# Decay powers spread by TensorE instead of by DMA, and low parts of the last products made row by row

## What was changed

There are four edits. The powers for the queries (`q_pow`) no longer come from DRAM: a small matrix that selects heads is a new input, six float32 matmuls after the first step of the start spread the row of powers over the partitions into PSUM, and VectorE copies them to `q_pow` and to a new `k_pow`, which GpSimd uses for the keys in place of a column of `decay`. The first segments have 16, 10 and 12 products where they had 20, 8 and 10. The eight loads of the stored w3 product are issued after tile 3 of the last weight sets and not after tile 5. And in each of the last four gate steps the high and low parts of all of T2, T3, T4 and B22 of one row are made, where only T2's were made there and the rest after the gates.

```diff
-SEGMENTS = [20, 8, 10, 10, 10, 6]
+SEGMENTS = [16, 10, 12, 10, 10, 6]
+POW_COPY_AFTER = 6
...
-SPLIT_G = {name: i for i, name in enumerate([(t, r) for t in (T1, T2, T3, T4, B22) for r in range(ROWS)])}
-SPLIT_AHEAD = [[(T4, 0), (T4, 1)], [(T4, 2), (T4, 3)], [(B22, 0), (B22, 1)], [(B22, 2), (B22, 3)]]
+SPLIT_G = {name: i for i, name in enumerate([(T1, r) for r in range(ROWS)] +
+                                            [(t, r) for r in range(ROWS) for t in (T2, T3, T4, B22)])}
...
+        k_pow = sb("k_pow", [P, H, 1])
+        selector = g[0:H, 0, :].rearrange("h (a m) -> h a m", a=PAIRS)
...
+        q_spread = acc[:, 2, 0:PAIRS * BLOCK].rearrange("p (a i) -> p a i", a=PAIRS)
+        k_spread = acc[:, 3, 0:H]
...
@@ block.sync
-            for hh in range(2):
-                of_head = bass.AP(pow_dram, 2 * BLOCK * hh + BLOCK, [[0, D], [4 * BLOCK, PAIRS], [1, BLOCK]])
-                sp.dma_start(q_pow[half(hh), :, 0, :], of_head).then_inc(q_pow_loaded, 16)
...
-                if ORDER[w] == ("again", 5):
+                if ORDER[w] == ("again", 3):
                     wait_then_step(g1_ready, F2)
                     for f in range(F2):
                         sp.dma_start(raw34(f), w34_dram.ap()[f]).then_inc(raw34_loaded, 16)
@@ block.gpsimd
-                nc.gpsimd.tensor_tensor(keys, keys, decay[:, :, BLOCK - 1:BLOCK].to_broadcast([P, H, D]), ALU.mult).then_inc(k_decayed, 1)
+                nc.gpsimd.tensor_tensor(keys, keys, k_pow[:, :, :].to_broadcast([P, H, D]), ALU.mult).then_inc(k_decayed, 1)
...
-                    pool.wait_ge(q_pow_loaded, 32)
+                    pool.wait_ge(q_pow_copied, 1)
...
-            pool.wait_ge(decay_loaded, 32)
+            pool.wait_ge(k_pow_copied, 1)
@@ block.scalar
+            act.dma_start(selector, head_selector).then_inc(selector_loaded, 16)
...
-                right_hi(T1 if f < ROWS else T2, f % ROWS)
-            for row in range(ROWS):
-                right_hi(T3, row)
+                for t in [T1] if f < ROWS else [T2, T3, T4, B22]:
+                    right_hi(t, f % ROWS)
...
-            for t in (T4, B22):
-                for row in range(ROWS):
-                    right_hi(t, row)
@@ block.vector
-            for w in range(len(EARLY_34)):
+            for w in range(POW_COPY_AFTER):
+                weight_lo(w)
+            dve.wait_ge(pow_spread, 1)
+            nc.vector.tensor_copy(k_pow[:, :, :], k_spread.rearrange("p (h o) -> p h o", o=1)).then_inc(k_pow_copied, 1)
+            nc.vector.tensor_copy(q_pow[:, :, 0, :], q_spread).then_inc(q_pow_copied, 1)
+            for w in range(POW_COPY_AFTER, len(EARLY_34)):
                 weight_lo(w)
...
                 for t in [T1] if f < ROWS else [T3, T2, T4]:
                     make_right(t, f % ROWS)
-                right_lo(T1 if f < ROWS else T2, f % ROWS)
+                for t in [T1] if f < ROWS else [T2, T3, T4, B22]:
+                    right_lo(t, f % ROWS)
                 for _ in range(SPLIT_SUMS34.get(f, 0)):
                     sums34_lo(j)
                     j += 1
...
-            for row in range(ROWS):
-                right_lo(T3, row)
             for d in range(2):
-                for name in SPLIT_AHEAD[d]:
-                    right_lo(*name)
                 dve.wait_ge(pair_ready, 2 + d + 1)
...
             for d in range(2):
-                for name in SPLIT_AHEAD[2 + d]:
-                    right_lo(*name)
                 dve.wait_ge(pair_ready, 4 + d + 1)
@@ block.tensor
                 pe.wait_ge(q_and_k_loaded[PLACES[c]], loads_of(c))
-                if c > 0:
+                if c == 0:
+                    pe.wait_ge(k_pow_copied, 1)
+                else:
...
+            pe.wait_ge(selector_loaded, 16)
+            pe.wait_ge(pow_chain, POW_STEPS)
+            for p in range(PAIRS):
+                nc.tensor.matmul(q_spread[:, p, :], selector[:, p, :], pow_row[:, BLOCK:2 * BLOCK], start=True, stop=True)
+            for b in range(2):
+                last = nc.tensor.matmul(k_spread[half(b), :], pow_row[:, BLOCK - 1:2 * BLOCK - 1], selector[:, :, 0:P:D],
+                                        start=True, stop=True, skip_group_check=True)
+            last.then_inc(pow_spread, 1)
             w34_products(HALF, first_product(1))
             score(0)
```

More of the change, by code:

```diff
@@ L234, with build @@
 COPY_BEFORE = [("w3", K34 + RING34 - 1), ("out", W_OUT_AHEAD)]
-def build(nc, attn, lam, weights, outT):
+def build(nc, attn, lam, head_selector, weights, outT):
     with ExitStack() as ctx:
@@ L455, in build @@
         pow_stored = sem("pow_stored")
+        selector_loaded = sem("selector_loaded")
         decay_loaded = sem("decay_loaded")
-        q_pow_loaded = sem("q_pow_loaded")
+        pow_spread = sem("pow_spread")
+        k_pow_copied = sem("k_pow_copied")
+        q_pow_copied = sem("q_pow_copied")
         q_and_k_loaded = [sem(f"q_and_k_loaded{i}") for i in range(len(places))]
@@ L1166, in _ @@
             dve.wait_ge(decay_loaded, 32)
-            dve.wait_ge(q_pow_loaded, 32)
             w = len(EARLY_34)
@@ L1835 @@
         "lam": np.ascontiguousarray(np.asarray(lam).reshape(H, 1)),
+        "head_selector": np.ascontiguousarray(np.repeat(np.eye(H, dtype=np.float32), D, axis=1).reshape(H, PAIRS, P)),
         "weights": np.ascontiguousarray(np.concatenate([w3_t, w_last, by_hidden(w_in), moe_w_out.reshape(F1, P, TOK), w12])),
```

## The program it belongs to

```python
# q, k, v: (2, 8, 768, 64), block = 64; rel = i - j inside a block
Dmask = np.where(rel >= 0, lam[:, None, None] ** rel[None, :, :], 0.0)
lam_pow = lam[:, None, None] ** (pos[None, :, None] + 1)      # for the queries
rev_pow = lam[:, None, None] ** (block - 1 - pos[None, :, None])  # for the keys
for b in range(nb):
    intra = np.einsum('bhic,bhjc->bhij', qb, kb) * Dmask[None]
    intra = np.einsum('bhij,bhjd->bhid', intra, vb)
    inter = np.einsum('bhid,bhde->bhie', qb * lam_pow[None], kv_state)
    out[:, :, sl] = intra + inter
    kv_state = lam_block * kv_state + np.einsum('bhsd,bhse->bhde', kb * rev_pow[None], vb)
# x = out as (1536, 512)
h = x @ w_in;  x = np.maximum(0.01 * h, h) @ w_out      # 512 -> 2048 -> 512
return ((x @ w1) * (x @ w2) @ w3) @ w_out2              # 512 -> 1024 -> 1024 -> 512
```

## Where the time went without the edit

| | before |
|---|---|
| time, median of 3 | 514.28 us (514.07 to 516.25) |
| profiled execution | 514.28 us, span 512.4 us |
| TensorE busy | 506.2 us (99%) |
| VectorE busy | 354.9 us (69%) |
| ScalarE busy | 200.7 us (39%) |
| GpSimd busy | 94.4 us (18%) |
| granted TensorE clock (share of full speed) | 1.0 |

### Its profile

The page is one execution under the profiler, slowest core; times in us unless marked ns, Lnnn a source line. Parts: engine busy times, 40 slices in busy tenths (PEclk is TensorE's granted clock), DMA queues, the critical chain, the costliest instruction groups (busy, mean ns, idle before and its releaser), DMA issues.

```text
span 512.4 us, 9101 instructions
## 1 busy us (share of the span) xinstructions
PE 506.2 (99%) x3568; PEld 417.8 (82%) x3568; DVE 354.9 (69%) x537; ACT 200.7 (39%) x356; POOL 94.4 (18%) x101
## 2 busy tenths in 40 slices
PE   8999999999999999999999999999999999999997
PEld 7878888788888888888888888888888888888885
DVE  4667456658686877776764777597777755878962
ACT  5354243343556534333311446443333214473520
POOL 2213123111122211333300020323333300000000
PEclk9999999999999999999999999999999999999999
DMA  8998582544121111111010020212221115240012
GB/s 291 328 396 314 156 299 87 159 147 116 52 81 45 42 41 42 42 42 40 3 41 0 22 83 22 84 49 90 71 76 63 43 43 204 87 161 0 23 40 102
DMA packets 27193, 51.57 MB, mean 101 GB/s; under 512 B 4360, under 2 KB 4624, under 8 KB 27152
## 3 DMA queue, kind: packets, MB, share of 16 engines
q1 hardware_dynamic: 24688, 43.53, 25.5%
q10 hardware_dynamic: 2432, 7.47, 4.4%
q0 software_dynamic: 32, 0.00, 0.0%
HBM read 45.74 MB, written 5.25 MB: 100 GB/s over the span
## 4 chain that ended last, share of the span: by engine, by line
PE 93%; DMA 3%; SPq 2%; issue 1%; POOL 0%; ACT 0%; DVE 0%; DVEq 0%; ACTq 0%
PE acc L1439 11%; PE acc L1440 11%; PE acc L1441 11%; PE hid L1639 10%; PE hid L1640 10%; PE hid L1638 10%; PE hid L1439 7%; PE hid L1440 6%; PE hid L1441 6%; DMA stage<-weights 2%; DMA pow_dram<-g 1%; PE hid L1496 1%; PE acc L1765 1%; PE acc L1764 1%; PE acc L1766 1%; PE hid L1468 1%
## 5 line engine op out<-in xcount | busy, mean ns | idle before, releaser
L1439 PE MATMUL acc<-g_hi,wb 128*128 128x512 f32 x224 | 87.6, 391 | 0.0
L1440 PE MATMUL acc<-g_lo,wb 128*128 128x512 f32 x224 | 87.2, 389 | 0.0
L1441 PE MATMUL acc<-g_hi,wb 128*128 128x512 f32 x224 | 87.2, 389 | 0.0
L711 POOL TENSOR_TENSOR w_in_lo_place<-stage 128x256 f32<-128x256 f32 x16 | 13.2, 826 | 211.0 <-PE hid L1640 121.0
L1439 PE MATMUL hid<-xy_hi,wa_hi 128*128 128x512 f32 x128 | 50.3, 393 | 0.0
L1441 PE MATMUL hid<-xy_hi,wa_lo 128*128 128x512 f32 x128 | 49.8, 389 | 0.0
L1440 PE MATMUL hid<-xy_lo,wa_hi 128*128 128x512 f32 x128 | 49.8, 389 | 0.0
L1638 PE MATMUL hid<-wa_hi 128*128 128x512 f32 x128 | 49.8, 389 | 0.0
L1639 PE MATMUL hid<-wa_lo,wa_hi 128*128 128x512 f32 x128 | 49.8, 389 | 0.0
L1640 PE MATMUL hid<-wa_hi,wa_lo 128*128 128x512 f32 x128 | 49.8, 389 | 0.0
L1439 PEld LDWEIGHTS acc<-g_hi,wb 128*128 128x128 f32 x224 | 42.0, 188 | 8.9
(11 more groups left out here) (222 smaller groups left out, 931.6 us busy)
## 6 DMA issues: line engine op xcount, KB each, us to landing
stage<-weights SPq DMA_DIRECT2D x109, 256.0 KB, 3.1
w_out_place<-attn ACTq DMA_DIRECT2D x12, 512.0 KB, 4.9
x_hi_place<-attn SPq DMA_DIRECT2D x4, 512.0 KB, 8.5
w_out_place<-attn SPq DMA_DIRECT2D x4, 512.0 KB, 8.2
w_dram<-x_lo_place SPq DMA_DIRECT2D x8, 256.0 KB, 5.4
stage<-w_dram SPq DMA_DIRECT2D x8, 256.0 KB, 2.7
outT<-x_hi_place SPq DMA_DIRECT2D x7, 256.0 KB, 3.1
x_lo_place<-attn SPq DMA_DIRECT2D x2, 512.0 KB, 5.9
```

Of the source, the lines that this page charges most:

```text
L711: nc.gpsimd.tensor_tensor(s_1, a21, a22, ALU.add).then_inc(s_made, 1)
L1439: nc.tensor.matmul(out, w_hi, a_hi, start=first, stop=False)
L1440: nc.tensor.matmul(out, w_hi, a_lo, start=False, stop=False)
L1441: return nc.tensor.matmul(out, w_lo, a_hi, start=False, stop=final)
```

## On the chip

The kernel now needs 1.0% more time.

The changed kernel takes 519.85 us, the median of four runs (519.63 to 519.90), against 514.17 us; the ratio is 1.0105 with a 95% interval of 1.0073 to 1.0139. That is 3.8 to 7.1 us more. The profiled execution took 518.86 us with a span of 517.0 us, 4.6 us over the span before. A row's clock is the granted one: 1.0 is 2.4 GHz, 0.5 is 1.2 GHz. g1(0) to g1(7) are the eight row blocks that TensorE multiplies in the first output product, one in each step; `g_lo` holds the low part of such a block.

What follows compares the result with a forecast made beforehand. The prediction took TensorE to bound the kernel almost everywhere (busy 506.2 of 512.4 us). It summed 514.28 - 0.8 (late-tile wait) + 0.7 (six f32 matmuls) + 2.8 (stall for g1(7)) = 517.0 us, range 514.8 to 518.8.

Steps and rivals of the forecast that it cites:

- The side and the mechanism: Whole kernel: slower, chance 0.50 for over 0.5%, because added VectorE low parts delay g1(7) and stall TensorE 2.8 us.
- VectorE's chain from gate step 4 on: Steps 4 to 6: three more low parts each, 5.5 us in all, end the split of g1(7) at 483.1 us.
- the parts made early save nothing behind the gates: After the gates: late low parts no longer made there save nothing, as VectorE waits for TensorE, 2.57 us at first join.
- the price of the wait: TensorE before g1(7): wanted at 480.28 us, a stall of 2.8 us, added to the time at that length.
- The wait for late weight tiles: Before the second w3 part: q_pow loads leave the queue, so TensorE's 0.8 us wait goes, about -0.8 us.
- The six f32 matmuls: Start: they stand in TensorE's line and cost 0.7 us, scaled from a 256-column f32 record of 0.47 us.
- the gains of the start: Start: about 0.8 us won by removing the late-tile wait, summed with the later 2.8 us stall.
- The strongest other side: VectorE regains its lag, g1(7) is split in time and only the start counts: 513.8 us; within 0.5% had chance 0.44.

## Afterwards

### Why the prediction was wrong, and where it was right

The forecast was 517.0 us with a range up to 518.8; measured were 519.85 us.

**Main cause of the outcome.** The low parts of T3, T4 and B22, made in the gate steps, stand in VectorE's line in front of the low part of g1(7), the last of the eight row blocks of the first output product. TensorE needs that one for the last step of this product, and stood idle for 3.6 us until it came; then it ran six matmuls at half clock (one every 0.43 us, not 0.23). With the old order of these parts alone put back, the kernel took 513.79 us, as fast as before (ratio 0.9994, 0.998 to 1.0009). With the new order alone in the old kernel it took 519.37 us. With VectorE's low part of g1(7) moved ahead of only the two low parts before it (2.3 us of work), the wait was 1.7 us and the time 516.94 us. And with every part still made in its new gate step, but g1(7) and the sums' low parts ahead of them, it took 514.37 us, with no wait. So it is neither the amount of VectorE's work nor the new start.

**The side and the mechanism were right.** The prediction counted VectorE's chain from gate step 4 on: three more low parts a step at 0.61 us, ending with g1(7) at 483.1 us. It ended at 482.66 (481.98 + 0.68), and TensorE went on at 482.72, where it had taken g1(7) at 480.28 before: 2.4 us later, where the prediction had 2.7 us in all (0.8 won at the start, 0.7 lost there, 2.8 of wait). It was also right that the parts made early save nothing behind the gates: VectorE waited 5.90 us before the first join and not 2.57.

**The failed step: the price of the wait.** The prediction added the wait at its own length, as if TensorE went on at the speed that it had before, and so put the matmuls behind it at no cost. In the trace six matmuls then took 2.72 us, 1.36 us more than at full clock, and the next one another 0.12 us (0.35 us to its successor, not 0.23): 1.5 us that the sum does not have. The granted clock was 0.57 and 0.58 in the two stretches after the wait, and 1.00 before and behind. The Trainium skill, "TensorE: Matmul & The Clock Gate", Part 1, says that the throttled clock is the default state and that activity releases it; the trace agrees, and by that rule a wait can be paid twice, once idle and once in slower matmuls. It is not paid twice each time: in the old kernel with only the new order, a wait of 2.7 us brought no fall in the profiled execution (517.15 us). Three others had a lower mean clock (518.90, 519.84, 522.62 us). With 1.5 us for the clock the prediction would have been 518.5 us, still 1.3 us under the measured time.

**What else the difference holds.** The profiled executions are 4.6 us apart (514.28 and 518.86 us): 2.4 us by which TensorE took g1(7) later, 1.5 us of slower matmuls, and 0.65 us at the end, where the last store landed 2.9 us after its issue and not 1.8. The prediction had nothing for this last term. It stands in the traces of all four kernels with the new start and in neither of the two without it; no run says why.

**The wait for late weight tiles: right.** The loads of the query powers left the queue, the tile that had come late was issued 1.4 us earlier and landed at 29.5 us and not at 31.0 (it took 10.0 us in both), and TensorE's wait of 0.82 us before the second half of the w3 products is gone in each of the kernels with the new start. It was 1.15 us in the old kernel with only the new order. The new segments were never taken out alone, so their share is not shown. A pause of 0.43 us near 97 us, for which the profile names no cause and which the prediction did not count, is gone with it.

**The six f32 matmuls: undersized.** They were put at 0.7 us and held TensorE for 1.25 us. The estimate scaled a 256-column matmul down by its columns; the records of the small ones (8 for four matmuls, 1.10 us) show 0.14 us each. Even so the new start gains TensorE 0.44 us (471.02 against 471.46 us from the end of the first product step to g1(7), with the old order of the last parts), since 1.7 us was won behind the six, more than the 0.82 us of the one wait. The later landing of the last store takes it back. As measured, the start gives nothing: -0.2 us against the old kernel, with an interval of -1.0 to +0.5 us.

**A sum that should not have been one.** The prediction added the gains of the start to the wait. TensorE came to the end of the last gate 1.34 us earlier than before (477.58 against 478.92), 0.89 us of it because the first product step happened to end at 7.93 us in that execution and not at 8.82, and it waited nearly that much longer, since VectorE was full. With the new order in the old kernel TensorE was ready at 480.12 and not 478.94, and went on at 482.97 against 482.72. What is won ahead of such a place is worth next to nothing there. In numbers the error was small, since the forecast gain (0.8 us) and cost (0.7 us) of the start nearly cancel.

**The strongest other side** (VectorE catches up, 513.8 us) did not come; VectorE had little more than the 1.46 us of idle time that the prediction counted.

**Left open.** The medians are 5.7 us apart and the profiled executions 4.6 us. The other 1.1 us are 1.0 us by which the timed runs of the changed kernel are longer than its profiled execution (519.85 and 518.86 us), and 0.1 us in the old kernel. They have no trace, and their mean granted clock was 0.997, not lower than the 0.996 of the profiled one; no run here says where the 1.0 us is.

### What to carry to other kernels

An engine whose share of busy time is 69% can still be full in the stage that counts. Before work is pulled forward into its line, look for what the bottleneck engine needs next from the same line, and put the new work behind it: here the same low parts in the same steps cost 5.5 us in front of it (519.85 against 514.37 us) and nothing measurable behind it. Give the price of a new TensorE wait of some microseconds an upper end above its length, with the matmuls after it at half clock (here 1.5 us on top of 3.6), and do not add to it what TensorE gains ahead of that place.

### What the runs showed of the hardware

The fall of the clock is not a fixed price. After a wait of 3.6 us it came in the profiled execution, and the mean clock was 0.997 in each of the four timed runs. With a wait of 2.7 us the profiled execution kept the full clock, and the three others had means of 0.997, 0.993 and 0.990. With waits of 1.7 and 0.6 us one of four had 0.996. Without any such wait, 0.997 came in one of 19 runs of the old kernel (516.52 us against a median of 513.95). A mean of 0.998 or 0.999 cost nothing that can be seen: with g1(7) made first, two runs at 0.998 took 513.44 and 513.70 us. In the changed kernel's trace 0.3 us of what the mean lacks lies after the last matmul (0.90 from 514 to 517 us).

The start varies as well. The instructions of TensorE up to the end of the first product step are the same in all kernels here, and yet that step ended at 8.82 us in the kernel before, at 7.93 in the changed one, and at 8.19 with the old order of the last parts, since the matmuls came to one every 0.23 us sooner or later. So 0.9 us of difference between two single traces at the start are no effect of a change. The granted clock reads 1.00 up to 8 us in each trace, also where two 128x512 matmuls take 1.02 us (4.96 to 5.98 in the kernel before), so only their spacing shows it. The Trainium skill, "TensorE: Matmul & The Clock Gate", Part 1, calls the number of slow matmuls at the start variable from run to run, and these rows agree.
